# Attention, then a small MLP: the first pair's loads joined, unit-matrix products on TensorE, and more slots for maxima and raw weights

### What does this kernel compute?

```python
q_rot, k_rot = rotate(q), rotate(k)
scores = 1.0 / np.sqrt(D) * np.matmul(q_rot, k_rot.transpose(0, 1, 3, 2))
attn = np.exp(scores - np.max(scores, axis=-1, keepdims=True))
attn = attn / (np.sum(attn, axis=-1, keepdims=True) + 1e-09)
x = np.matmul(attn, v)                     # then to 2304 x 512
h = x @ w_in                               # 2304 x 1024
sm = softmax(h); solu = h * sm
ln = (solu - mean(solu)) / np.sqrt(var(solu) + 1e-06) * g_ln
return ln @ w_out                          # 2304 x 512
```

### Which lines change?

It has six parts. The first pair's planes are ordered queries, crossed queries, keys, crossed keys, and come with the tables in three transfers, keys before queries; VectorE multiplies two planes at a time, GpSimd takes the copy of the first pair's queries into the other half and the setting of ones in the first operand, and its later products are by keys and queries instead of by cosine and sine. TensorE multiplies the unit matrix by itself 24 times at the start, once after each early row product and 8 times ahead of the first score; nothing reads the outcome. The second pair's maxima go through alternately two of the three slots for their first four row products, and are placed a step or so earlier. The raw weight block has two buffers, its load is issued a pair earlier. The first up-product runs in steps 0 to 2 of the last pair instead of 1 to 4, and its exponential after step 3 instead of 5.

```diff
-FIRST_MAXIMA = [[], [], [], [0], [1, 2], [3, 4], [5, 6], [7], [8]]
+FIRST_MAXIMA = [([], []), ([], []), ([], [0]), ([1], [2]), ([3], [4]), ([5], []), ([6], []), ([7], []), ([8], [])]
+SPARE = 4
+WARM_START, WARM_ROW, WARM_SCORE = 24, 1, 8
...
-        w_raw = sb("w_raw", [P, 512])
+        w_raw = [sb(f"w_raw{c}", [P, 512]) for c in range(2)]
...
         def maxima(n, s):
             if n + 1 >= PAIRS:
-                return []
-            return FIRST_MAXIMA[s] if n == 0 else [s]
+                return [], []
+            return FIRST_MAXIMA[s] if n == 0 else ([s], [])
+
+        def max_slot(k):
+            if k < STEPS:
+                return max_ps[k % 3], k - 2
+            if k < STEPS + SPARE:
+                return max_ps[2 * ((k - STEPS) % 2)], k - 1
+            return max_ps[0], k
...
             def load_w(m):
-                if m >= 1:
-                    sp.wait_ge(w_lo_done, m)
-                sp.dma_start(w_raw[:, :], w_d[m, :, :]).then_inc(w_loaded, 16)
+                if m >= 2:
+                    sp.wait_ge(w_lo_done, m - 1)
+                sp.dma_start(w_raw[m % 2][:, :], w_d[m, :, :]).then_inc(w_loaded[m % 2], 16)
...
-            for i in range(2):
-                sp.dma_start(rope[:, i, :], rope_d[:, i, :]).then_inc(rope_loaded[i], 16)
-                sp.dma_start(X[0][:, 2 * i + 1, :], x_d[0, :, 2 * i + 1, :]).then_inc(x_first[2 * i + 1], 16)
-            for i in range(2):
-                sp.dma_start(X[0][:, 2 * i, :], x_d[0, :, 2 * i, :]).then_inc(x_first[2 * i], 16)
+            sp.dma_start(rope[:, :, :], rope_d[:, :, :]).then_inc(rope_loaded, 16)
+            for i in (1, 0):
+                sp.dma_start(X[0][:, 2 * i:2 * i + 2, :], x_d[0, :, 2 * i:2 * i + 2, :]).then_inc(x_first[i], 16)
...
+            load_w(0)
             sp.wait_ge(kb_ones[1], 2)
             for n in range(PAIRS):
...
-                    load_w(n - 1)
+                    load_w(n)
...
-            load_w(PAIRS - 1)
...
         @block.gpsimd
...
+            def times_rope(m, i, done):
+                x = x_of(m)[:, 2 * i:2 * i + 2, :]
+                nc.gpsimd.tensor_tensor(x, x, rope[:, :, :], ALU.mult).then_inc(done, 1)
...
+            def first_second_queries(a):
+                at = COLS[a]
+                pool.wait_ge(rot_done, 1)
+                nc.gpsimd.tensor_copy(QK[0][other(a), 0, at:at + S], x_of(0)[own(a), 1, :]).then_inc(hi_done[a], 1)
...
+            pool.wait_ge(kb_zero[0], 3)
+            nc.gpsimd.memset(KB[0][D:D + 1, 0, 0:S].bitcast(F32), 1.0).then_inc(kb_ones[0], 1)
+            pool.wait_ge(kb_ones[0], 1)
+            nc.gpsimd.memset(KB[0][0:1, 0, S + TAIL:WIDE].bitcast(F32), 1.0).then_inc(kb_ones[0], 1)
+            pool.wait_ge(kb_ones[0], 2)
...
-            for i in range(2):
-                pool.wait_ge(rope_loaded[i], 16)
+            for a in range(2):
+                first_second_queries(a)
+                pool.wait_ge(hi_done[a], 2)
+            pool.wait_ge(rope_loaded, 16)
...
         @block.scalar
...
             for a in range(2):
                 first_high(a, 0)
-                second_queries(0, a)
...
                     if s == 5:
                         take_o(n, 0)
-                        if n == PAIRS - 1:
-                            exp_h(0)
+                    if s == 3 and n == PAIRS - 1:
+                        exp_h(0)
...
         @block.vector
...
             def first_times(i):
-                dve.wait_ge(rope_loaded[i // 2], 16)
+                x = X[0][:, 2 * i:2 * i + 2, :]
+                dve.wait_ge(rope_loaded, 16)
                 dve.wait_ge(x_first[i], 16)
-                nc.vector.tensor_tensor(X[0][:, i, :], X[0][:, i, :], rope[:, i // 2, :], ALU.mult)\
-                  .then_inc(first_done[i], 1)
+                nc.vector.tensor_tensor(x, x, rope[:, :, :], ALU.mult).then_inc(first_done[i], 1)
...
-            dve.wait_ge(kb_zero[0], 3)
-            nc.vector.memset(KB[0][D:D + 1, 0, 0:S].bitcast(F32), 1.0).then_inc(kb_ones[0], 1)
-            nc.vector.memset(KB[0][0:1, 0, S + TAIL:WIDE].bitcast(F32), 1.0).then_inc(kb_ones[0], 1)
             first_times(1)
-            first_times(3)
             first_add(1, first_keys)
             first_times(0)
-            first_times(2)
             first_add(0, rot_done)
...
         @block.tensor
...
+            def keep_warm(count):
+                for _ in range(count):
+                    nc.tensor.matmul(score_ps[:, 0, 0:P], ident[:, :], ident[:, :], start=True, stop=True)
...
             def weigh_tails(n):
                 c = n % 2
                 if n >= 1:
                     pe.wait_ge(o_taken, 2 * n)
+                else:
+                    pe.wait_ge(max_taken, STEPS + SPARE)
...
+            pe.wait_ge(pool_const, 1)
+            keep_warm(WARM_START)
             for i in range(STEPS - 1):
                 row_scores(0, i)
+                keep_warm(WARM_ROW)
+            keep_warm(WARM_SCORE)
             for n in range(PAIRS):
                 for s in range(STEPS):
                     score(n, s)
                     if n == 0 and s == 0:
                         row_scores(0, STEPS - 1)
-                    for i in maxima(n, s)[:1]:
+                    for i in maxima(n, s)[0]:
                         row_scores(n + 1, i)
-                    if n == PAIRS - 1 and 1 <= s <= 4:
-                        if s == 1:
+                    if n == PAIRS - 1 and s <= 2:
+                        if s == 0:
                             pe.wait_ge(w_lo_done, 2 * KC)
                             pe.wait_ge(max_taken, STEPS * PAIRS)
-                        for i in range(UPS // 4):
-                            up(0, (s - 1) * (UPS // 4) + i)
+                        for i in range(UPS // 3):
+                            up(0, s * (UPS // 3) + i)
...
-                    for i in maxima(n, s)[1:]:
+                    for i in maxima(n, s)[1]:
                         row_scores(n + 1, i)
```

More of the change, by code:

```diff
@@ L87, in attention_then_mlp @@
         v_loaded = [sem(f"v_loaded{c}") for c in range(2)]
-        rope_loaded = [sem(f"rope_loaded{i}") for i in range(2)]
-        x_first = [sem(f"x_first{i}") for i in range(4)]
+        rope_loaded = sem("rope_loaded")
+        x_first = [sem(f"x_first_{s}") for s in "qk"]
         x_third = sem("x_third")
         gain_loaded = sem("gain_loaded")
-        w_loaded = sem("w_loaded")
+        w_loaded = [sem(f"w_loaded{c}") for c in range(2)]
         rows_early = [sem(f"rows_early{c}") for c in range(2)]
@@ L97, in attention_then_mlp @@
         inv_in = sem("inv_in")
-        cos_done = sem("cos_done")
-        sin_done = sem("sin_done")
-        first_done = [sem(f"first_{s}_done") for s in ("cos_q", "cos_k", "sin_q", "sin_k")]
+        keys_done = sem("keys_done")
+        queries_done = sem("queries_done")
+        first_done = [sem(f"first_{s}_done") for s in "qk"]
         first_keys = sem("first_keys")
@@ L314, in _, with rotate @@
         def _(pool):
[L315 to L323, removed]
+            def times_rope(m, i, done):
+                x = x_of(m)[:, 2 * i:2 * i + 2, :]
+                nc.gpsimd.tensor_tensor(x, x, rope[:, :, :], ALU.mult).then_inc(done, 1)
+            def rotate(m):
+                times_rope(m, 1, keys_done)
+                times_rope(m, 0, queries_done)
+            def first_second_queries(a):
+                at = COLS[a]
+                pool.wait_ge(rot_done, 1)
+                nc.gpsimd.tensor_copy(QK[0][other(a), 0, at:at + S], x_of(0)[own(a), 1, :]).then_inc(hi_done[a], 1)
             def divide(m):
@@ L373, in _ @@
                     pool.wait_ge(x_loaded[n % 2], uses(n + 2) * 16 - (0 if n % 2 else 32))
-                    times_cos(n + 2)
-                    times_sin(n + 2)
+                    rotate(n + 2)
                     pool.wait_ge(rot_done, n + 3)
@@ L402, in first_high @@
                     act.wait_ge(rot_done, 1)
-                nc.scalar.activation(QK[0][own(a), i, at:at + S], x_of(0)[own(a), 2 + i, :], ACT.Copy)\
+                nc.scalar.activation(QK[0][own(a), i, at:at + S], x_of(0)[own(a), 2 * i + 1, :], ACT.Copy)\
                   .then_inc(first_hi_k[a] if i else hi_done[a], 1)
@@ L407, in second_queries @@
                 c, at = m % 2, COLS[a]
-                nc.scalar.activation(QK[c][other(a), 0, at:at + S], x_of(m)[own(a), 2, :], ACT.Copy)\
+                nc.scalar.activation(QK[c][other(a), 0, at:at + S], x_of(m)[own(a), 1, :], ACT.Copy)\
                   .then_inc(hi_done[a], 1)
@@ L412, in copy_keys @@
                 c, at = m % 2, COLS[a]
-                act.wait_ge(hi_done[a], 2 * m + 1)
+                if m == 0:
+                    act.wait_ge(first_hi_k[a], 1)
+                else:
+                    act.wait_ge(hi_done[a], 2 * m + 1)
                 nc.scalar.activation(KB[c][own(a), 0, at:at + S], QK[c][own(a), 1, at:at + S].bitcast(F32), ACT.Copy)\
@@ L445, in w_high @@
             def w_high(m):
```

(30 more changed lines are left out.)

11 lines of the change are left out of this document (4 added, 7 removed).

### What does the profiler show before the change?

The page is one execution under the profiler, slowest core; times in us unless marked ns, Lnnn a source line. Parts: engine busy times, 40 slices in busy tenths (PEclk is TensorE's granted clock), DMA queues, the critical chain, the costliest instruction groups (busy, mean ns, idle before and its releaser), DMA issues.

```text
span 521.5 us, 7337 instructions
## 1 busy us (share of the span) xinstructions
PE 495.7 (95%) x2608; PEld 413.9 (79%) x2608; DVE 341.9 (66%) x554; ACT 253.5 (49%) x379; POOL 117.3 (22%) x84
## 2 busy tenths in 40 slices
PE   0799999989999999999999998999999999999997
PEld 0578888878888888888888876888888888888876
DVE  6957766776777677767774257967555666666550
ACT  3356776766677767776784341322222222222121
POOL 4701254235423542354321101001000000000000
PEclk9799999999999999999999999999999999999999
DMA  9115344534454545453612210010100000000001
GB/s 295 47 27 140 125 150 114 151 124 142 133 146 143 159 105 150 144 163 93 172 30 75 67 43 24 1 64 20 41 20 21 20 22 21 21 20 21 20 35 47
DMA packets 42789, 43.77 MB, mean 84 GB/s; under 512 B 31617, under 2 KB 31617, under 8 KB 40833
## 3 DMA queue, kind: packets, MB, share of 16 engines
q1 hardware_dynamic: 42728, 43.30, 27.7%
q10 hardware_dynamic: 24, 0.00, 0.0%
HBM read 33.63 MB, written 4.79 MB: 74 GB/s over the span
## 4 chain that ended last, share of the span: by engine, by line
PE 80%; issue 5%; SPq 5%; DMA 4%; DVE 3%; ACT 2%; ACTq 0%; POOL 0%; DVEq 0%; POOLq 0%
PE ps L831 19%; PE ps L858 18%; PE ps L844 17%; PE ps L800 14%; PE ps L773 7%; PE ps L868 3%; DMA w_raw<-w_in 3%; PE ps L813 2%; SPq L225 1%; DMA X<-x_in 1%; DVE nm L581 1%; SPq L216 1%; ACT p_main L434 1%; SPq L255 0%; SPq L254 0%
## 5 line engine op out<-in xcount | busy, mean ns | idle before, releaser
L581 DVE TENSOR_REDUCE nm<-ps 128x1 fp32r<-128x576 f32 x144 | 108.5, 756 | 74.9 <-PE ps L773 73.0
L831 PE MATMUL ps<-p_main,V 128*128 128x288 f32 x512 | 146.2, 409 | 0.0
L434 ACT ACTIVATE p_main<-ps 128x576 f32<-128x576 f32 x128 | 83.0, 648 | 52.8 <-PE ps L800 50.9
L800 PE MATMUL ps<-QK 128*128 128x288 f32 x320 | 97.4, 386 | 6.8 <-ACT p_main L434 3.7
L831 PEld LDWEIGHTS ps<-p_main,V 128*128 128x128 f32 x512 | 91.2, 192 | 14.3 <-ACT p_main L434 0.2
L858 PE MATMUL ps<-w_hi,QK 128*128 128x512 f32 x288 | 101.7, 421 | 0.0
L844 PE MATMUL ps<-w_hi,KB 128*128 128x512 f32 x288 | 92.8, 393 | 0.0
L773 PE MATMUL ps<-QK 128*128 128x288 f32 x320 | 68.8, 309 | 13.8 <-ACT QK L408 12.3
L800 PEld LDWEIGHTS ps<-QK 128*128 128x128 f32 x320 | 58.6, 192 | 27.6 <-ACT p_main L434 8.3
L317 POOL TENSOR_TENSOR X<-X,rope 128x1152 f32<-128x1152 f32 x14 | 37.1, 2653 | 141.3 <-DVE w_lo L598 112.0
L800 PE MATMUL ps<-KB 128*128 128x288 f32 x320 | 68.7, 297 | 0.0
(11 more groups left out here) (66 smaller groups left out, 523.8 us busy)
## 6 DMA issues: line engine op xcount, KB each, us to landing
X<-x_in SPq DMA_DIRECT2D x14, 1152.0 KB, 5.1
V<-v_in SPq DMA_DIRECT2D x32, 160.0 KB, 2.8
out<-X SPq DMA_DIRECT2D x18, 256.0 KB, 2.0
w_raw<-w_in SPq DMA_DIRECT2D x16, 256.0 KB, 3.0
xT<-oe SPq DMA_DIRECT2D x16, 144.0 KB, 2.4
inv<-inv_rows SPq DMA_DIRECT2D x16, 144.0 KB, 3.0
xT<-oe SPq DMA_DIRECT2D x16, 128.0 KB, 2.3
inv<-inv_rows SPq DMA_DIRECT2D x16, 128.0 KB, 3.0
```

Source lines behind the costliest of these rows:

```text
L434: nc.scalar.activation(dst[:, :].rearrange("p (b c) -> p b c", b=2), score_ps[:, :, 0:HALF], ACT.Exp, scale=SCALE).then_inc(exp_done, 1)
L581: nc.vector.tensor_reduce(nm[g][:, at:at + 1], src[:, :, 0:HALF], AX_XY, ALU.max, negate=True)\
L800: ins = nc.tensor.matmul(score_ps[:, half, 0:HALF], keys[:, of:of + P], queries[:, to + half * HALF:to + (half + 1) * HALF], start=(g == 0 ...
L831: ins = nc.tensor.matmul(o_ps[a][:, half, 0:HALF], v, p[:, half * HALF:(half + 1) * HALF], start=(k == 0), stop=(k == 9))
```

### What were the times without the change?

| | |
|---|---|
| median of three runs | 521.86 us (521.09 to 523.84) |
| the profiled execution's own time | 523.28 us |
| span in its profile | 521.5 us |
| TensorE (PE) busy | 495.7 us, 95% |
| VectorE (DVE) busy | 341.9 us, 66% |
| ScalarE (ACT) busy | 253.5 us, 49% |
| GpSimd (POOL) busy | 117.3 us, 22% |
| chain that ended last | PE 80%, issue 5%, SyncE's queue 5%, DMA 4% |

### What was expected?

The prediction took the kernel as bound by TensorE, 495.7 us busy of 521.5. Its terms, 1.2 + 3 + 0.7 + 1.5 + 1 = 7.4 us, all on the path, gave 514.5 us, range 511 to 519.

### Did it help?

New time over old: 0.9932, so faster.

| | before | after |
|---|---|---|
| median | 521.91 us (521.09 to 523.84, 4 runs) | 518.63 us (518.39 to 518.84, 4 runs) |
| ratio | | 0.9932, 95% interval 0.9904 to 0.9959 |
| profiled execution: own time, span | 523.28, 521.5 us | 518.72, 516.7 us |
| TensorE busy | 495.7 us | 503.0 us, of it 8.0 and 2.2 us for the two blocks of unit-matrix products |

The kernel got faster by 0.7% (by the ratio), less than half of the 7.4 us that were forecast. It lies inside the stated range of 511 to 519 us, near the upper end. The spans differ by 4.8 us because the profiled run of before (523.28 us) was one of its longer ones; the medians count.

A forecast was written before the change was run, and what follows sets the result against it.

The forecast's parts named there:

- The start: Before the first row product: three transfers instead of six, and the copy on GpSimd beside ScalarE's, take off 1.2 us.
- The clock: From 20 to 28 us: unit products fill the stretch of little work, so the clock stays up, 3 us back.
- The prediction's way to the other side: 24 unit products run into first row product at half clock; drop moves to another early stretch: 524 us; slower 0.03.
- The slots: From 32 to 36 us and behind: second pair's maxima in two slots, earlier, take some TensorE idle time, 0.7 us.
- The second raw buffer: 100 to 120 us and elsewhere: second raw weight buffer takes ScalarE's wait for weights out of the path, 1.5 us.
- The earlier up-product: At 320 to 330 us: up-products a step earlier shorten TensorE's 1.72 us idle, 1 us.

The follow-up runs named there:

- the new order: Changed kernel with pair 0's nine maxima first, GpSimd's pair 2 rotation held back, ScalarE's high part of pair 1 after the second exponential: 515.86 us, ratio 0.9885.

### Why was the prediction wrong?

The direction was right; of the 7.4 us forecast 3.3 us came. The time still fell inside the stated range, whose upper end left room for that, while three of the five terms, 5.2 of the 7.4 us, gave nothing. The main cause of the outcome is that only two of the six parts give anything. Two raw weight buffers and two slots for the second pair's maxima, put alone into the kernel before, gave 518.17 us against 522.04 us, at least as much as the whole change (518.83 us in the same sitting). Put in one by one they gave 2.0 and 1.3 us (2.3 and 1.9 us by the ratios); taking the slots out of the changed kernel cost 1.8 us.

**The start, forecast 1.2 us, measured nothing.** The step that failed is the assumption that everything behind the first row product moves with it. The first row product does start earlier, at 11.67 us instead of 12.33 us, and the first score at 19.55 us instead of 20.78 us. But the value product of pair 0 waits for the last of its nine maxima, and the ninth ended at 23.54 us after and 23.39 us before the change. Ahead of the last four maxima VectorE has the first low part of the queries and then the sum of pair 1's rotation, and both hang on GpSimd's two products of pair 1 (5.24 us in all): the sum needs them, and the low part, which runs beside them, ended 0.6 us after them in ten traces, however early it began. It began at 15.89 us instead of 17.12 us and took 2.81 us instead of 1.33 us, so it ended at 18.70 us instead of 18.45 us, and the lead was gone. GpSimd's products began at 12.85 us instead of 12.60 us, because GpSimd first does the copy that was given to it (2.29 us); VectorE's keys, which they wait for otherwise, were only 0.2 us earlier (12.23 against 12.43 us). The new start alone, in the kernel before, took 522.23 us against 522.60 us, ratio 0.9995 (0.9982 to 1.0009). The prediction read the chain of waits as if its next links were fixed: the chain names the wait that ended last, and the ninth maximum had ended only 0.6 us before the value product began.

**The clock, forecast 3 us, measured nothing.** Two steps failed. The first is the assumption that the unit-matrix products keep the clock up: in the changed kernel it was 0.95 from 20 to 24 us, where TensorE then was busy for 1.51 us only, and 0.62 from 24 to 28 us, where it worked. The gap between the first scores and the value product, which VectorE's maxima make, came behind the filling.

The second is the price of the slow stretch, taken as the time that 25 products lost. Up to the value product TensorE was not what the kernel waited for: without the unit-matrix products the changed kernel had a clock of 0.50 from 20 to 24 us, its value product began at 24.00 us instead of 23.88 us, and it took 518.52 us, as with them. Only the part behind the value product costs. In two traces of kernels that differ only from the last pair on, the clock from 24 to 28 us was 1.00 in one and 0.62 in the other, and the first products of pair 1's 64 tail keys, a mark that every kernel passes, came at 51.2 and 52.2 us: 1.0 us.

Put into the kernel before alone, the unit-matrix products gave a ratio of 0.9990 (0.9976 to 1.0005), with the clock at 0.60 from 24 to 28 us. The prediction's way to the other side, a drop that moves to an earlier stretch, came about in some runs (0.61 to 0.65 from 12 to 16 us), and there it cost nothing that can be seen, since VectorE and GpSimd set the pace; 524 us was never near. The reverse case bears the account out: in an order with all nine maxima first and ScalarE's high part later, leaving the unit-matrix products out cost 3.7 us (519.57 against 515.86 us, in two sittings; 3.3 us by the ratios).

The Trainium skill, "TensorE: Matmul & The Clock Gate", section "What's actually happening", says that a default of 1.2 GHz is lifted to 2.4 GHz by activity. The traces agree as to the two levels: whole windows were granted 0.50 and 1.00, and two score products took 0.85 us at a granted clock near 0.5 and 0.53 us at 1.00. They do not show the lower level as the start: at 12 to 16 us, after 12 us with no work, the kernel before was granted 1.00.

**The slots, forecast 0.7 us, measured 1.3 to 1.8 us.** Mechanism right, size too small: the prediction took 0.7 us from TensorE's idle time from 32 to 36 us and little behind it. With one slot every row product waits for the maximum ahead of it, and both wait for VectorE's sum of pair 2 (1.36 us). With two slots the time from pair 0's tail products to pair 1's fell from 20.1 us to 17.5 us; 0.6 us of that had only moved ahead of pair 0's, so 2.0 us stood at pair 1's mark.

**The second raw buffer, forecast 1.5 us, measured 2.0 us.** The mechanism was right, the size nearly. It was priced by TensorE's idle time in one window, where the wait hit hardest, and a few tenths elsewhere; the 13 pairs of the middle gave 2.2 us in the trace, the last pair 0.7 us.

**The earlier up-product, forecast 1 us, measured nothing.** The step that failed is the assumption that it would shorten the 1.72 us idle at 320 to 330 us. That wait is of the second tile's transposes for its normalized rows (L889 for VectorE's L677); it has no link to the first up-product and is 1.7 us before, after, with the up-product put back and in the new order alike. The work was moved, 1.0 us later at pair 15's tail products, 0.9 us back behind them; with it put back the kernel took 518.39 us, ratio 0.9925 (0.9906 to 0.9944).

**What VectorE loses beside GpSimd.** The profile before already showed this cost. A low part of 64 x 576 elements, two inputs from SBUF, takes VectorE 0.75 us alone. Beside GpSimd's products of pair 1 the first one of the queries took 1.33 us before and 2.81 us after the change, and the first one of pair 1's keys, beside the products of pair 2, 2.45 and 2.90 us; the maxima, read from PSUM, took 0.69 to 0.76 us either way. The Trainium skill, "GPSIMD Engine Reference", section "1. Specifications", states contention with VectorE for instructions with two SBUF inputs. The traces agree for the low parts. Holding back GpSimd's products of pair 2 is not the way to win here: without that hold the new order was 0.2 us slower, within the spread.

Not settled: whether the copy on GpSimd does harm. With it back on ScalarE the kernel took 517.61 us, ratio 0.9914 (0.9886 to 0.9941), against 0.9932 (0.9904 to 0.9959). Nor was ScalarE's part of the new order run by itself.

### What carries over to other kernels?

Before a wait in the chain is given its whole price, look for the next thing that the same consumer needs, and when it comes: here the ninth maximum at 23.4 us capped whatever was gained ahead of it. Taking that cap away by VectorE's order alone gave nothing either (518.09 us), since ScalarE then waited for pair 1's sum ahead of the second exponential; both orders together gave 2.8 us. A low clock costs only where TensorE is waited for: nothing ahead of the value product, 1.0 us behind it, over 3 us once the other engines were out of the way. So fill TensorE's gaps after the order is right, and see in the trace where the clock then falls. Of the terms of this forecast, the share of waiting in the chain that recurs in the steady part (one transfer a pair) was the safest.

### What was not expected of the hardware?

- Filling can lower the clock where it is wanted. In four traces with the 24 products at the start and a pause of TensorE behind them (3.09 us with the first up-product back at its place), the granted clock was 0.61 to 0.65 from 12 to 16 us, while the kernels without them had 1.00 there. With the first up-product back the fifth maximum then ended 0.9 us later than in the changed kernel, without effect on the value product. These four traces had 1.00 from 20 to 28 us, where the changed kernel fell to 0.62 in one trace and 0.58 in another. With the products alone in the kernel before, the clock was low in both places, 0.69 from 12 to 16 us and 0.60 from 24 to 28 us. Why the stretch falls here in one run and there in another stays open.
- The mean granted clock of one and the same kernel differs from run to run between 1.000 and 0.992. In two runs of the changed kernel it was 0.990, both at 519.71 us, where its others took 518.4 to 518.8 us.
- A VectorE operation of 0.75 us took up to 2.95 us beside GpSimd, nearly four times as long. The first low part of the queries ended 0.6 us after GpSimd's two products both where it had begun 0.7 us before their end (kernel before, 1.33 us long) and where it had begun 2.2 us before it (changed kernel, 2.81 us long).
